# Low halves of the Strassen sums moved from GpSimd to VectorE in a DeltaNet and mixture kernel

**Trace summary.** How to read it: one execution, slowest core, us unless ns; L and a number is a source line. 1 busy time by engine, 2 the same in 40 slices (tenths; PEclk the granted TensorE clock), 3 DMA queues, 4 the chain that set the end, 5 groups by cost and what they waited for, 6 DMA issues and landing times.

```text
span 2304.5 us, 56857 instructions
## 1 busy us (share of the span) xinstructions
PE 2164.1 (94%) x24694; PEld 1612.5 (70%) x24694; DVE 1558.5 (68%) x3067; ACT 1001.6 (43%) x1889; POOL 780.8 (34%) x640
## 2 busy tenths in 40 slices
PE   4699999999999989999999999999999999999999
PEld 3577777777777856666666667777776666667776
DVE  7776666666665346777677776776777677776666
ACT  3555555555555443334443333333344443333333
POOL 6343443344443241343332232232232232233212
PEclk9799999999999999999999999999999999999999
DMA  3201111011100010000000000000000000000000
GB/s 96 83 10 23 23 23 23 16 23 23 23 10 13 25 60 27 3 1 28 28 1 29 28 1 29 28 1 29 28 1 28 28 1 28 29 1 1 29 28 29
DMA packets 92826, 54.09 MB, mean 23 GB/s; under 512 B 75776, under 2 KB 89088, under 8 KB 92192
## 3 DMA queue, kind: packets, MB, share of 16 engines
q1 hardware_dynamic: 89712, 44.14, 6.9%
q10 hardware_dynamic: 2864, 6.30, 0.7%
HBM read 45.72 MB, written 4.72 MB: 22 GB/s over the span
## 4 chain that ended last, share of the span: by engine, by line
PE 62%; DVE 15%; POOL 8%; ACT 8%; issue 6%; DMA 0%; POOLq 0%; DVEq 0%; SPq 0%
PE pC L753 12%; PE pB L753 9%; PE pM L743 7%; PE pM L653 7%; POOL mid L949 7%; PE pM L667 5%; PE pA L753 4%; PE pP L743 4%; PE pZ L743 4%; ACT mid L1160 3%; DVE s L1485 2%; DVE mid L1481 2%; ACT mid L1154 2%; PE pC L483 2%; PE pP L499 2%
## 5 line engine op out<-in xcount | busy, mean ns | idle before, releaser
L949 POOL TENSOR_TENSOR mid<-s,mid 128x1024 f16<-128x1024 f32 x144 | 306.3, 2127 | 1007.4 <-ACT mid L1160 1007.3
L743 PE MATMUL pM<-x,wop 128*128 128x512 f16 x1728 | 388.7, 379 | 0.0
L743 PEld LDWEIGHTS pM<-x,wop 128*128 128x128 f16 x1728 | 168.9, 98 | 204.0
L753 PE MATMUL pC<-wop,mid 128*128 128x192 f16 x3456 | 308.7, 246 | 0.0
L1149 ACT ACTIVATE h<-pP 128x512 f32<-128x512 f32 x96 | 57.3, 597 | 544.7 <-PE pP L743 544.7
L753 PEld LDWEIGHTS pC<-wop,mid 128*128 128x128 f16 x3456 | 287.4, 98 | 0.0
L1160 ACT ACTIVATE mid<-s 128x1024 f16<-128x1024 f32 x192 | 203.0, 1057 | 142.1 <-DVE s L1487 140.4
L753 PE MATMUL pB<-wop,mid 128*128 128x192 f16 x2304 | 214.2, 246 | 24.5 <-POOL mid L949 24.5
L653 PE MATMUL pM<-x,mid 128*128 128x256 f16 x1728 | 222.7, 276 | 6.4 <-DVE g L1327 5.5
L667 PE MATMUL pM<-mid 128*128 128x256 f16 x1728 | 226.7, 283 | 0.0
L891 POOL TENSOR_TENSOR mid<-g,mid 128x256 f16<-128x256 f32 x192 | 130.2, 686 | 280.3 <-ACT mid L1059 280.2
(11 more groups left out here) (211 smaller groups left out, 3603.8 us busy)
## 6 DMA issues: line engine op xcount, KB each, us to landing
stage<-in_moe_w SPq DMA_DIRECT2D x15, 1536.0 KB, 6.6
k_in<-in_k SPq DMA_DIRECT2D x24, 192.0 KB, 3.5
x<-in_q SPq DMA_DIRECT2D x24, 192.0 KB, 3.6
v_in<-in_v SPq DMA_DIRECT2D x24, 192.0 KB, 3.0
out<-mid SPq DMA_DIRECT2D x12, 384.0 KB, 2.4
x<-in_moe_w_in ACTq DMA_DIRECT2D x1, 3072.0 KB, 11.0
x<-in_moe_w_out ACTq DMA_DIRECT2D x1, 3072.0 KB, 12.7
wop<-in_moe_w SPq DMA_DIRECT2D x1, 1536.0 KB, 11.3
```

Of the source, the lines that this page charges most:

```text
L743: ins = pe.matmul(dst[:, :], a, b, start=kd == 0 and m_ == 0, stop=kd == KD - 1 and m_ == 2)
L753: ins = pe.matmul(bank_[:, i * DH:(i + 1) * DH], a, b, start=start and i == 0 and j == js[0] and m_ == 0, stop=stop and i == 1 and j == js ...
L949: nc.gpsimd.tensor_tensor(aop[:, 1, S1:, j, :], s32[:, g % 2, :, :], aop[:, 0, S1:, j, :], ALU.subtract).then_inc(s_s_lo, 1)
```

**Timings so far.**

| | before |
|---|---|
| median of three executions | 2306.08 us |
| the profiled execution's own time | 2306.19 us |
| its span in the trace | 2304.5 us |
| TensorE (PE) busy | 2164.1 us, 94% |
| VectorE (DVE) busy | 1558.5 us, 68% |
| ScalarE (ACT) busy | 1001.6 us, 43% |
| GpSimd (POOL) busy | 780.8 us, 34% |
| mean granted TensorE clock | 0.983 |
| chain that ended last | PE 62%, DVE 15%, POOL 8%, ACT 8%, issue 6% |

**Reference program.**

```python
def _moe2_ref(x, w_gate, w1, w2):             # x 3072 x 384, w1 8 x 384 x 1024, w2 8 x 1024 x 384
    P = np.exp(logits - max); eight times: rows and columns of P are normalised
    for e in range(E):
        h = np.maximum(x @ w1[e], 0.0)
        ye = h @ w2[e]
        out += P[:, e:e + 1] * ye
```

**Modification.** GpSimd's low halves and their place in its order are dropped. VectorE takes all four: the low halves of pair j-1 come right after the first difference of pair j (L1476), ahead of the first sum that reads pair j's second tile, and those of pair 3 stay after the four pairs. One semaphore, counted once for each pair, takes the place of two. TensorE's waits stand at the same places: three pairs before S2, the fourth before the products of pair 3.

```diff
@@ TensorE, second_product
-                pe.wait_ge(s_s_lo, (JQ - 1) * (blk + 1))
+                pe.wait_ge(s_s_lo, JQ * blk + JQ - 1)
...
-                pe.wait_ge(s_s_lo_last, blk + 1)
+                pe.wait_ge(s_s_lo, JQ * (blk + 1))
@@ GpSimd
-            def low_sums(blk, j):
-                g = blk * JQ + j
-                pool.wait_ge(s_s_hi, g + 1)
-                nc.gpsimd.tensor_tensor(aop[:, 1, S1:, j, :], s32[:, g % 2, :, :], aop[:, 0, S1:, j, :],
-                                        ALU.subtract).then_inc(s_s_lo, 1)
...
             for blk in range(NE * NBLK):
                 e, n = divmod(blk, NBLK)
-                for j in range(JQ - 1):
-                    low_sums(blk, j)
                 if e + 1 < NE and n >= 2:
                     weight_sums(e + 1, n - 2)
@@ VectorE, first_halves
                 if j >= 2:
-                    blk_, j_ = divmod(j - 2, JQ)
-                    dve.wait_ge(s_s_hi, j - 1)
-                    if j_ < JQ - 1:
-                        dve.wait_ge(s_s_lo, (JQ - 1) * blk_ + j_ + 1)
-                    else:
-                        dve.wait_ge(s_s_lo_last, blk_ + 1)
+                    dve.wait_ge(s_s_lo, j - 1)
                 nc.vector.tensor_tensor(s[2], h[0], h[1], ALU.subtract)
+                if j % JQ:
+                    low_sums(j - 1)
                 dve.wait_ge(s_a2_hi, j + 1)
...
+            def low_sums(j):
+                dve.wait_ge(s_s_hi, j + 1)
+                nc.vector.tensor_tensor(aop[:, 1, S1:, j % JQ, :], s32[:, j % 2, :, :], aop[:, 0, S1:, j % JQ, :],
+                                        ALU.subtract).then_inc(s_s_lo, 1)
...
                 for j in range(JQ):
                     first_halves(blk * JQ + j)
-                low_sums_last(blk)
+                low_sums(blk * JQ + JQ - 1)
```

More of the change, by code:

```diff
@@ L276, in deltanet_moe @@
         s_s_lo = sem("s_lo")
-        s_s_lo_last = sem("s_lo_last")
         s_ye_done = sem("ye_done")
```

**Forecast.** TensorE was taken to bound the experts' part, apart from its waits before S2. The terms 20 x 0.5 + 21 x 0.2 - 7 x 0.15 = 13 us gave 2293 us, range 2280 to 2309 us.

**Outcome.** Faster: a run takes 0.83% less time than it did.

The changed kernel takes 2286.56 us (median of four, 2285.49 to 2288.49) against 2306.10 us: a ratio of 0.9917, 95% interval 0.9900 to 0.9935, or 19.5 us less. The profiled execution took 2288.49 us by its own time, with a span of 2286.8 us in the trace.

A forecast was written before the change was run, and what follows sets the result against it.

The forecast's parts named there:

- the main cause: Before S2 in each of 48 blocks: TensorE waits about half a microsecond for GpSimd's pair 2 low halves, 24.5 us in all.
- two gains too small: In the forecast's sum: 0.5 us in each of 20 plain blocks and 0.2 us in each of 21 weight-sum blocks.
- The gain of a plain block: In blocks without weight sums: pair 2's low halves end near 1806.5, as A11 ends, giving back about 0.5 us each.
- the list of waits: TensorE's 48 waits before S2 for GpSimd, 24.5 us in all, taken as the most the change gives back directly.
- VectorE's longer loop: VectorE's work per pair: about 4.2 us against TensorE's 3.9 us, so some 0.3 us behind over three pairs.
- the difference that GpSimd had held up: The 256-wide tensor_tensor on L1485: should fall from 1.03 us beside GpSimd to 0.41 us with GpSimd quiet.
- The 0.1 us that it was to cost before A11: At A11's start: VectorE's last L1466 ends near 1804.4, where A11's products start at 1804.42, costing about 0.1 us.
- The feared slower end: Before A11: last L1466 delayed 0.9 us, not 0.3; 48 blocks lose 0.4 us each, 2325 us; slower 0.13.
- The weight sums: GpSimd's sums in 28 blocks move into the pairs' work: 0.2 us won in 21 blocks, 0.15 us lost in seven.
- The 1.1 us that the forecast took for the longest piece: GpSimd's weight sums in 28 blocks: pieces up to 1.1 us long, which hold up VectorE's tensor_tensors.

**Why the prediction was right, and where its sum went wrong.**

The forecast was 2293 us, faster, and the kernel came to 2286.56 us: 19.5 us won where 13 were forecast. The direction and the main cause were right; the sum left out one large loss and made two gains too small.

**The main cause, as forecast.** Before, TensorE waited in every block for GpSimd's 2.13 us on the low halves of pair 2, the last that its S2 products (the second group of a block's second product) need. VectorE does them in 1.23 us, and S2 now follows A11, the first group, at once: 1.98 us from start to start for 2.64. That it is this pair alone is shown from both sides, each time with GpSimd's other work held behind the block's low halves: with pair 2's low halves alone on VectorE the kernel took 2274.1 us, with all four pairs on VectorE 2274.3 us, and with pair 2's alone put back on GpSimd 2311.0 us, beside 2305.9 us before. The moves of pairs 0 and 1 are worth nothing measurable; a quiet GpSimd during the pairs also is worth nothing by itself.

**The gain of a plain block: 0.5 us forecast, 0.67 us measured** (30.07 to 29.40 us). The forecast took the list of waits at its word, 24.5 us in 48 waits, and called this the most that could come back. The list counts idle time from the modelled end of the last A11 matmul, 2.14 us after the group's start, while the next group can start 1.98 us after it when nothing is awaited. Over 48 blocks start to start gives 32 us, not 24.5; and with GpSimd's scalings and weight sums held out of the pairs' way the kernel took 2274.3 us, 31.6 us less than the kernel before. A wait's price is the start-to-start distance with it less that without it.

**VectorE's longer loop: 4.2 us for a pair forecast, 4.07 us measured** (starts of the low halves 1793.97 and 1798.04) against TensorE's 3.9. The forecast set its loop against TensorE's pace and not against the loop before, which had been 4.03 us already: GpSimd's low halves of one pair and the next began at 1800.84 and 1804.87 (timeline, before):

```profile
1800.84 2.12 POOL L949 TENSOR_TENSOR mid<-s,mid 128x1024 f16<-128x1024 f32 x1 [1.91 <-ACT mid L1160]
```

So 1.23 us of new work lengthened the loop by 0.04 us. About 0.5 us came back on the difference that GpSimd had held up, as forecast, and most of the rest fell into the 0.9 us for which VectorE had waited for ScalarE in each pair. The 0.1 us that it was to cost before A11 didn't come: a plain block's A11 starts 15.54 us after the block's start in both kernels. The feared slower end, a last quarter so late that TensorE loses more before A11 than it saved, needed a loop slower than this.

**The weight sums: 0.2 us gain in 21 blocks and 0.15 us loss in seven forecast.** The 1.1 us that the forecast took for the longest piece is the mean of pieces of 0.59 and 1.62 us. They did move forward into the pairs. But in the fourth to sixth block of experts 2 to 7 the full 0.67 us came back: the sums run 3.5 to 6.6 us after the block's start, on the first pair, and A11 starts no later for them. In the third block of these experts, where the weights land in the middle, 0.13 to 0.54 us was still won (29.93 to 29.52 us against 30.06). Only in the first expert, where VectorE also does the balancing arithmetic, did little stay: 0.16 us each in blocks 4 and 5.

**The step that failed: what else stood in GpSimd's order.** The forecast asked this only of the weight sums. Behind the low halves stood also five scalings of the first expert's output. They wait for the balanced weights once and for nothing else; what had spread them over three blocks was the low halves, which follow TensorE's pace. With those gone, all five run in the sixth block in one piece of 14.52 us, and that block takes 41.00 us instead of 30.05. VectorE's two-input differences last up to 2.97 us for 0.42, and TensorE waits 1.93 and 6.69 us. Behind the second wait it runs nine matmuls at half its clock, 4.02 us for 2.11, but they still end 0.38 us before VectorE lets the next group start. That the scalings are the cause is shown by one added wait that holds them to their blocks: the sixth block takes 29.99 us and the kernel 2276.1 us, 10.5 us less.

**The sum, then.** By blocks of the two profiled runs: 26.5 us from blocks 7 to 48, 3.4 us from the first five, 10.95 us lost in the sixth. That is 18.9 us; the forecast's 13 us came nearer to it than its terms deserve, because two terms that were too small stood against one that was missing.

**What to carry to other kernels.**

When work leaves an engine, read the rest of that engine's program: an instruction without a wait of its own may have been paced by what stood ahead of it, and it needs a wait in its stead. Of several moved pieces find the one with the deadline, and test it alone from both sides; the others may be worth nothing. Price a wait by the start-to-start distance of the groups around it, not by the listed idle time, which starts from a modelled end.

**What the runs showed of the hardware that was not expected.**

A GpSimd tensor_tensor doesn't slow a VectorE instruction whose two inputs lie in SBUF down in proportion; it holds it up until about its own end. Beside the five scalings a 128x256 VectorE tensor_tensor with both inputs in SBUF took 2.97 us instead of 0.42, while a scalar_tensor_tensor of the same width that reads one input from PSUM took 0.41 us in the same stretch. A 128x192 scalar_tensor_tensor with both inputs in SBUF was held up too: with the scalings held back to their blocks it took 2.53 us beside a scaling of 2.76 us, and the next one 0.40 us. The Trainium skill, "SBUF — State Buffer", section "SBUF: two separate sides", states this as an exclusive lock that whichever starts first keeps for the whole instruction, taken by VectorE operations in a two-port mode or with two SBUF inputs; the trace agrees for those with two SBUF inputs. A VectorE tensor_scalar with one tensor and a column of scalars as its inputs was held up as well, 2.81 us beside a scaling of 2.77 us, where two of them take 0.55 us with GpSimd quiet; no run here tells which of the two conditions applies to it. VectorE holds GpSimd up in turn: in the kernel before, the scaling that met VectorE's low halves of pair 3 took 3.73 us for 2.76. The five scalings took 14.52 us in one piece beside VectorE, and 5.47, 5.47 and 2.76 us, together 13.70, when they were spread.
